# Attention scores of the first twelve steps as eight 64x64 matmuls on four tiles of the array

**Trace summary.** How to read it: one execution, slowest core, us unless ns; L and a number is a source line. 1 busy time by engine, 2 the same in 40 slices (tenths; PEclk the granted TensorE clock), 3 DMA queues, 4 the chain that set the end, 5 groups by cost and what they waited for, 6 DMA issues and landing times.

```text
span 746.1 us, 13224 instructions
## 1 busy us (share of the span) xinstructions
PE 739.7 (99%) x4744; PEld 715.4 (96%) x4744; DVE 530.9 (71%) x838; ACT 420.8 (56%) x901; POOL 95.2 (13%) x122
## 2 busy tenths in 40 slices
PE   9999999999999999999999999999999999999998
PEld 7887999998999999999999999999999999999998
DVE  5977988778555867888967978667788755455552
ACT  5866576646565345566545656446678444444541
POOL 2433374512443000000000000000000000000000
PEclk9999999999999999999999999999999999999999
DMA  8985777656884278988777887987997468778773
GB/s 322 320 298 155 239 227 231 227 156 224 258 267 149 75 266 320 332 302 297 259 249 261 306 303 281 337 311 272 324 385 296 132 168 233 211 205 237 213 198 120
DMA packets 96833, 185.82 MB, mean 249 GB/s; under 512 B 7936, under 2 KB 55680, under 8 KB 96768
## 3 DMA queue, kind: packets, MB, share of 16 engines
q1 hardware_dynamic: 90464, 172.00, 70.0%
q10 hardware_dynamic: 6304, 12.98, 4.9%
HBM read 116.52 MB, written 68.42 MB: 248 GB/s over the span
## 4 chain that ended last, share of the span: by engine, by line
PE 87%; DVE 4%; DMA 4%; POOL 1%; issue 1%; ACT 1%; SPq 1%; DVEq 0%; POOLq 0%; ACTq 0%
PE acc L385 15%; PE acc L387 14%; PE acc L386 14%; PE ps_scores L1653 4%; PE ps_more L385 4%; PE ps_more L387 3%; PE ps_more L386 3%; PE ps_values L386 3%; PE ps_values L385 3%; PE ps_values L387 3%; PE ps_turned L386 3%; PE ps_scores L386 3%; PE ps_turned L387 3%; PE ps_scores L387 3%; PE ps_scores L385 3%; PE ps_turned L385 3%
## 5 line engine op out<-in xcount | busy, mean ns | idle before, releaser
L1430 DVE TENSOR_TENSOR parts<-raw_c,parts 128x768 fp32r<-128x768 f32 x64 | 61.1, 958 | 62.9 <-ACT parts L940 62.7
L385 PE MATMUL acc<-parts,weights_a 128*128 128x384 f32 (+1 forms) x296 | 103.6, 350 | 0.4 <-DVE arena L1361 0.3
L387 PE MATMUL acc<-parts,weights_a 128*128 128x384 f32 (+1 forms) x296 | 101.4, 342 | 0.0
L386 PE MATMUL acc<-parts,weights_a 128*128 128x384 f32 (+1 forms) x296 | 101.2, 342 | 0.0
L385 PE MATMUL acc<-parts,weights_b 128*128 128x384 f32 x296 | 99.9, 337 | 0.0
L387 PE MATMUL acc<-parts,weights_b 128*128 128x384 f32 x296 | 98.9, 334 | 0.0
L386 PE MATMUL acc<-parts,weights_b 128*128 128x384 f32 x296 | 98.9, 334 | 0.0
L940 ACT ACTIVATE parts<-raw_c 128x768 fp32r<-128x768 f32 x64 | 54.2, 848 | 70.1 <-DMA raw_c<-g_between 66.5
L824 ACT ACTIVATE arena<-arena,negmax 128x128 f32<-128x128 f32 x144 | 56.4, 394 | 26.7 <-DVE negmax L1208 26.7
L385 PEld LDWEIGHTS acc<-parts,weights_a 128*128 128x128 f32 x296 | 55.6, 188 | 3.6 <-issue 0.9
L919 ACT ACTIVATE arena<-arena 128x384 f32<-128x384 f32 x72 | 35.8, 525 | 39.4 <-DVE arena L1303 18.3
(11 more groups left out here) (242 smaller groups left out, 1897.5 us busy)
## 6 DMA issues: line engine op xcount, KB each, us to landing
g_between<-arena SPq DMA_DIRECT2D x75, 384.0 KB, 4.8
raw_c<-g_between SPq DMA_DIRECT2D x64, 384.0 KB, 3.4
arena<-qk_steps SPq DMA_DIRECT2D x36, 512.0 KB, 4.7
arena<-p_between SPq DMA_DIRECT2D x42, 384.0 KB, 4.9
arena<-v_steps SPq DMA_DIRECT2D x36, 256.0 KB, 3.4
p_between<-arena SPq DMA_DIRECT2D x24, 384.0 KB, 5.5
x_between<-arena ACTq DMA_DIRECT2D x21, 384.0 KB, 5.0
arena<-x_between SPq DMA_DIRECT2D x21, 384.0 KB, 5.4
```

Of the source, the lines that this page charges most:

```text
L385: eng.matmul(out_ap, w_hi, m_hi, start=start, stop=False, skip_group_check=resumed)
L386: eng.matmul(out_ap, w_hi, m_lo, start=False, stop=False, skip_group_check=resumed)
L387: return eng.matmul(out_ap, w_lo, m_hi, start=False, stop=stop, skip_group_check=resumed)
L1430: dve.tensor_tensor(lo, t_source(k), hi.bitcast(F32), ALU.subtract).then_inc(t_lo, 1)
```

**Old kernel.**

- median of 3 runs: 748.6 us
- the profiled execution's own time: 747.88 us
- its span in the profile: 746.1 us
- TensorE matmul busy: 739.7 us (99%)
- VectorE busy: 530.9 us (71%)
- ScalarE busy: 420.8 us (56%)
- granted TensorE clock: 1.00 over the whole span
- TensorE in the chain of work that ended last: 87% of the span
- DMA, mean over the span: 249 GB/s

**Reference program.**

```python
def _attn_ref(q, k, v):                       # (4, 8, 576, 64) each, float32
    scores = scale * np.matmul(q, k.transpose(0, 1, 3, 2))
    ...
    mask = (rel >= 0) & (rel < window)        # window = 64
    scores = np.where(mask, scores, -1000000000.0)
    ...                                       # softmax over the last axis
    return np.matmul(attn, v).astype(np.float32)

x = attention output as (2304, 512)
x = ((x @ w1) * (x @ w2)) @ w3 @ w_out        # d_ff 1024
h = x @ w_in                                  # d_ff 2048
out = np.maximum(0.01 * h, h) @ w_out2
```

**Patch.** For steps 0 to 11 the scores of each head are a matmul of their own, with 64 rows (head dimension) and 64 queries, on one of four 64x64 tiles of the array. Heads 0 to 3 go to the first PSUM bank of the pair, heads 4 to 7 to the second, which was `ps_more`. For heads 4 to 7 the two halves of the partitions are swapped, so that all four tiles are used; the values matmuls take this into account in the columns that they read. The mask step reads the scores from both banks. The data that is loaded is the same, zeros included.

```diff
-        ps_s = ctx.enter_context(nc.psum_tensor("ps_scores", [P, 512], F32))
+        ps_pair = ctx.enter_context(nc.psum_tensor("ps_scores", [P, 1024], F32))
+        ps_s, ps_more = ps_pair[:, 0:512], ps_pair[:, 512:1024]
...
-        ps_more = ctx.enter_context(nc.psum_tensor("ps_more", [P, 512], F32))
...
+                found = ps_pair[:, :].rearrange("p (h k) -> p h k", h=HP)[:, :, 0:KW] if g < CSTEPS else \
+                    ps_s.rearrange("p (h k) -> p h k", h=HP)
                 dve.scalar_tensor_tensor(
-                    out=probs[:, r], in0=ps_s[:, :].rearrange("p (h k) -> p h k", h=HP), scalar=float(D) ** -0.5,
-                    in1=picked.unsqueeze(1).to_broadcast([P, HP, KW]),
+                    out=probs[:, r], in0=found, scalar=float(D) ** -0.5, in1=picked.unsqueeze(1).to_broadcast([P, HP, KW]),
                     op0=ALU.mult, op1=ALU.add).then_inc(masked, 1)
...
                 for h in range(H):
                     d = slice(h % 2 * D, (h % 2 + 1) * D)
                     w = slice(h * D, (h + 1) * D)
-                    last = pe.matmul(ps_v[d, h // 2 * BQ:(h // 2 + 1) * BQ], v_raw[:, g % 2, w], pt[:, w],
-                                     start=True, stop=True)
+                    turned_at = (h ^ (g < CSTEPS and h >= H // 2)) * BQ
+                    last = pe.matmul(ps_v[d, h // 2 * BQ:(h // 2 + 1) * BQ], v_raw[:, g % 2, w],
+                                     pt[:, turned_at:turned_at + BQ], start=True, stop=True)
...
+            def scores_tiled(g):
+                pe.wait_ge(qk_in[g % 2], 16 * (g // 2 + 1))
+                pe.wait_ge(masked, g)
+                for h in (0, 1, 4, 5, 2, 3, 6, 7):
+                    u, half, side = h // 2, h % 2, h // 4
+                    place = half ^ side
+                    d, x = slice(half * D, (half + 1) * D), slice(place * BQ, (place + 1) * BQ)
+                    last = pe.matmul(ps_pair[x, 2 * u * KW:(2 * u + 1) * KW], qk[d, g % 2, h * BQ:(h + 1) * BQ],
+                                     qk[d, g % 2, DM + u * KW:DM + (u + 1) * KW], start=True, stop=True)
+                last.then_inc(scores_done, 1)
...
                 for g in range(CSTEPS):
                     if SCORES0[g] == k:
-                        scores(g)
+                        scores_tiled(g)
```

**Outcome.** Change in run time: -0.24%.

The change makes the kernel faster, by a little: 746.77 us (745.78 to 747.76, 12 runs) against 748.43 us (747.61 to 750.59, 12 runs) for the kernel before, a ratio of 0.9976 with a 95% interval of 0.9968 to 0.9983. That is 1.7 us, with 1.3 to 2.4 us inside the interval. The profiled execution took 745.84 us, at a granted clock of 1.00 throughout.

The account below looks back on a forecast made before the run. TensorE was taken to bound the kernel: 0.44 us streaming plus 0.26 us for shape changes, up to 0.85 us a step against 0.89, saves 0.5 to 2.3 us over twelve steps, giving 747.3 us, range 745.9 to 753.0 us.

Parts of the forecast that it names:

- TensorE sets the pace there, so what a slot gains moves the end: Slot of 4.86 us between 45.05 and 49.91 us: TensorE's share is full, so its gain or loss counts twelve times.
- Four tiles at a time, 0.44 us of streaming: Scores of a step: sixteen records take 0.44 us four at a time, against 0.89 us before.
- The two changes of shape cost about 0.26 us, perhaps up to 0.41: Each slot: changing into the 64x64 tiles and back costs 0.17 + 0.09, about 0.26 us, priced from the values matmuls.
- up to 0.85: Scores of a step: 0.70 us expected, or up to 0.85 us if filling the tiles costs more.
- The strongest way to the other side: Scores in strict order: only two matmuls overlap, a step takes 1.26 us, kernel about 753.0 us; slower overall given 0.32.
- VectorE's read of two banks costs nothing: Mask step: VectorE reading the scores from two banks costs nothing that lies on the path.
- the sum: Twelve steps, each 0.04 to 0.19 us shorter than before, together save 0.5 to 2.3 us.

**Why the prediction was right.**

The main cause of the outcome is that the scores now stream on four tiles at once. Sixteen records of 128 columns (two for each matmul) take about 0.44 us where eight took 0.89 us, but the array has to change its shape twice more in each slot, which takes about 0.35 us back. The scores' share of the slot falls by 0.09 to 0.10 us, twelve times. With the full-array matmuls put back and all else of the change kept, the kernel took 748.46 us, as before (ratio 1.0002, 0.9992 to 1.0012). The prediction said 747.3 us with a range of 745.9 to 753.0 us, and 746.77 us was measured. The range was wide enough to take in both four tiles at work and two, so meeting it says little; the steps below say more. That the figure lies within 0.6 us is in part luck: too low a price for the changes of shape and a gain that was not foreseen partly cancel.

- *TensorE sets the pace there, so what a slot gains moves the end.* Right. Slots went from 4.86 to 4.77 us with TensorE's share full in both, and the gain was not lost later: step 12 began 1.2 us earlier in the profile although the first scores had begun 0.5 us later, and the last instruction ended 2.1 us earlier (744.0 against 746.1 us).
- *Four tiles at a time, 0.44 us of streaming.* Right. The sixteen records of a step begin in four groups of four, each group within some 20 ns. With the eight matmuls done twice, the kernel took 751.38 us and the scores' stretch grew by 0.44 us.
- *The two changes of shape cost about 0.26 us, perhaps up to 0.41.* The central figure was too small, and this is the term that was mis-sized: it was about 0.35 us. It had been read off the values matmuls alone, from their own stretch and the wait ahead of it, and a change is paid in the neighbours too. From the first load of the transposes to that of the scores it took 0.58 us where it had been 0.39 us: the scores' matmuls start 0.09 us later, and their first load no longer runs under the last transpose (0.10 us). Behind the scores the first weight-product matmul is followed by the second after 0.34 us, where it was 0.31 us. A step's cost was therefore 0.79 us (0.60 and the 0.19 added to the transpose) and not 0.70, inside the "up to 0.85" that was allowed. With the transpose moved ahead of the values, one change fewer in a slot, the slot fell to 4.61 to 4.64 us and the kernel to 745.43 us; in the slot without tiled scores, where that swap leaves as many changes, it brought nothing (4.00 against 3.97 us). So the price is one of changing shape. The Trainium skill, page "TensorEngine Tiling (Array Packing)", section "Key Properties", says that a change of the tiling mode drains the array; the slot that is 0.13 to 0.16 us shorter with one change fewer fits that, while what the array does in a change no run here shows.
- *The strongest way to the other side: both records of a float32 matmul need the same tile, and strict order would let only two overlap, 753.0 us.* It did not happen. In the changed kernel four records began within 20 ns, though the first four in the program belong to two matmuls and so to two tiles. With the heads in the order 0 to 7, whose first four matmuls have only two tiles between them, the kernel took 746.37 us and four records began within 40 ns. The Trainium skill, page "TensorE: Matmul & The Clock Gate", section "The mechanism", has matmuls start in strict program order; with two tiles at a time in that order the kernel would have taken, by an estimate from the rows here, 746.8 + 12 x 0.43 = 751.9 us, and here the measurement decides.
- *VectorE's read of two banks costs nothing.* Right: the kernel with the two banks alone measured 1.0002, and the mask step takes 0.69 us in either.
- *Not foreseen:* one gain of 0.33 us, from a wait of TensorE for VectorE in slot 12, the first slot without scores. TensorE now pauses behind the scores, so VectorE's mask step starts 0.17 us sooner relative to it. That shift also turned round a collision: a VectorE subtraction ahead of the split of the next weight piece had begun 0.06 us behind a GpSimd instruction and taken 1.50 us, and now began 0.02 us ahead of it and took 0.95 us. The split was ready 0.40 us before TensorE asked for it. With the full-array matmuls put back the wait was there again, at 0.31 us, and the subtraction took 1.47 us; with the eight matmuls done twice, in a scores stretch longer than the old one, there was no wait, so it does not go with the length of the scores. The point figure of 747.3 us had taken 1.3 us, about the middle of the 0.5 to 2.3 us that the sum gave; the steps brought 1.1 to 1.2 us of it, and this wait 0.33 us more.

What stays open: the profiled pair shows 1.68 us up to step 12, of which 1.1 to 1.2 and 0.33 are told. About half of the last 0.2 us lies in slots 1 to 3, where the loads' arrival differs between executions, and no run separates it from noise.

**What to carry to other kernels.**

Splitting a zero-padded full-array matmul over four tiles halves its streaming, but price the two changes of shape from the trace, about 0.15 to 0.2 us each here, against what is saved: a step of eight small matmuls saved 0.45 us of streaming and kept 0.10 us of it. Put groups that use tiles next to one another, since one change saved in a slot (about 0.15 us) was worth more than the tiling itself had brought there (0.10 us). And read the delay of a change in the groups on both sides of it: a stretch of untouched work looks longer when the next group's loads no longer run under it. A small shift in time can also change which of two engines goes first where they collide; here that was worth 0.33 us, a fifth of the whole gain.

**What the runs showed of the hardware.**

- The order of the matmuls within a tiled group made no difference (746.37 against 746.77 us). With four records under way from the start, the matmuls of heads 4 and 5 must have gone ahead of those of heads 2 and 3, whose tiles were busy, if a tile streams one record at a time; the records do not name the tiles.
- Leaving the column tiles costs the same whatever follows: the stretch of the values matmuls, from their first load to the next group's, was 0.61 to 0.62 us with the full array next and 0.61 us with 64x64 tiles next. What fell away when the two tiled groups became neighbours was the idle 0.17 us of the weight loads ahead of the scores.
- Matmuls for two row tiles that write the same partitions of PSUM, in two banks, ran at the same time as far as the records tell: four began within some 20 ns, which takes all four tiles (again if a tile streams one at a time), and those are two to each half of the output partitions.
- VectorE and GpSimd held each other up at the place ahead of slot 12. VectorE's subtraction of 768 columns took 0.95 to 1.02 us in the three kernels where it did not begin behind GpSimd's instruction L763, and L763 then took 1.45 to 1.55 us. In the three where L763 began first (0.74 us), the subtraction took 1.50, 1.47 and 1.14 us, and ended 0.82 us after the end of L763 each time.
